# Pacing the loads of the first stage, and cutting two vector passes over w_out into pieces

## What was changed

The loads of the first stage are issued under waits: each waits until the load two before it has landed, so that at most one other is under way. The load of w_out moves from behind k of the second round to behind q of the second round. The column sums of w_out are taken in four pieces of 128 columns, two of them at the end of the last round of queries and two in the old place; `w_sum` moves to the space of p. The low part of w_out is taken in two halves, the second behind the first copy of `slot_outT`.

```diff
--- before.py
+++ after.py
@@ -110,7 +110,7 @@
         hT = [c_cat[:, 0:FC, :], mix[:, 0:1024].rearrange("p (c s) -> p c s", c=FC)]
         h_sb = mix[:, 1280:2304]
         slot_outT = mix[:, 2304:2816].rearrange("p (k r s) -> p k r s", k=KC, r=4)
-        w_sum = mix[:, 2304:2816]
+        w_sum = p_all[:, :, :, :].rearrange("p r a c -> p (r a c)")[:, 0:512]
         o_sb = [region[:, 6 * PLACE + 256 * n:6 * PLACE + 256 * (n + 1)] for n in range(2)]
 
 
@@ -750,25 +750,47 @@
             sp.dma_start(phi_sb, phi).then_inc(phi_in, 16)
             sp.dma_start(gl[:, :], g_ln).then_inc(g_in, 16)
             sp.dma_start(p_all[:, 1:ROUNDS, :, :], p[1:ROUNDS].rearrange("i p a n -> p i a n")).then_inc(p_in[1], 16)
+
+
+            sp.wait_ge(q_in[0], 16)
             load_k(1, 0)
+            sp.wait_ge(q_in[1], 16)
             load_k(1, 1)
+            sp.wait_ge(k_in[0], 16 * 2)
+            load_v(1)
+            sp.wait_ge(k_in[1], 16 * 2)
+            load_q(1, 0)
+            sp.wait_ge(v_in[1], 16 * 2)
+            load_q(1, 1)
+            sp.wait_ge(q_in[0], 16 * 2)
             sp.dma_start(wslots[:, 3, :], w_out).then_inc(w_out_in, 16)
-            load_v(1)
-            load_q(1, 0)
-            load_q(1, 1)
+            sp.wait_ge(q_in[1], 16 * 2)
             load_k(2, 0)
+            sp.wait_ge(w_out_in, 16)
             load_k(2, 1)
+            sp.wait_ge(k_in[0], 16 * 3)
             load_weights(1)
+            sp.wait_ge(k_in[1], 16 * 3)
             load_v(2)
+            arrived(sp, 1)
             load_q(2, 0)
+            sp.wait_ge(v_in[1], 16 * 3)
             load_q(2, 1)
+            sp.wait_ge(q_in[0], 16 * 3)
             load_k(3, 0)
+            sp.wait_ge(q_in[1], 16 * 3)
             load_k(3, 1)
+            sp.wait_ge(k_in[0], 16 * 4)
             load_weights(2)
+            sp.wait_ge(k_in[1], 16 * 4)
             load_v(3)
+            arrived(sp, 2)
             load_weights(3)
+            sp.wait_ge(v_in[1], 16 * 4)
             load_q(3, 0)
+            arrived(sp, 3)
             load_q(3, 1)
+            sp.wait_ge(q_in[0], 16 * 4)
             load_weights(4)
 
             sp.wait_ge(s1_done, 2 * ROUNDS)
@@ -1389,6 +1411,10 @@
                 merge_u(n)
                 accumulate(n)
 
+            def column_parts(n):
+                c = slice(P * n, P * (n + 1))
+                return nc.vector.reduce_sum(w_sum[:, c], wo_raw[:, :, c].rearrange("p c d -> p d c"), axis=AX.X)
+
             nc.vector.memset(ones[:, :], 1.0)
             for x in range(2):
                 nc.vector.memset(attn[x][:, :, 2 * P:2 * P + 1], 1.0)
@@ -1403,6 +1429,10 @@
             for j in range(-1, ROUNDS + 1):
                 if j == ROUNDS - 1:
                     last_queries()
+                    dve.wait_ge(wo_step, 1)
+                    dve.wait_ge(s1_done, 2 * ROUNDS)
+                    column_parts(0)
+                    column_parts(1)
                 else:
                     one_round(j)
 
@@ -1415,8 +1445,8 @@
             nc.vector.tensor_copy(slotT[:, :, :], ps[:, 6, P:2 * P].rearrange("p (k s) -> p k s", k=KC))\
               .then_inc(slotT_done, 1)
 
-            dve.wait_ge(wo_step, 1)
-            nc.vector.reduce_sum(w_sum, wo_raw.rearrange("p c d -> p d c"), axis=AX.X).then_inc(wo_step, 1)
+            column_parts(2)
+            column_parts(3).then_inc(wo_step, 1)
             dve.wait_ge(colsum, 1)
             nc.vector.scalar_tensor_tensor(wo_raw, ps[:, 7, :].unsqueeze(1).to_broadcast([P, FC, DM]), -1.0 / FF, wo_raw,
                                            ALU.mult, ALU.add)\
@@ -1425,10 +1455,15 @@
                 dve.wait_ge(hT_psum, gg + 1)
                 nc.vector.tensor_copy(hT[gg], ps[:, 4:6, :].rearrange("p a (c s) -> p (a c) s", c=4)).then_inc(hT_done, 1)
 
+            def low_w_out(c):
+                return nc.vector.tensor_tensor(wo_lo[:, c:c + 4, :], wo_raw[:, c:c + 4, :], wo_hi[:, c:c + 4, :].bitcast(F32),
+                                               ALU.subtract)
+
             dve.wait_ge(wo_hi_done, 1)
-            nc.vector.tensor_tensor(wo_lo[:, :, :], wo_raw, wo_hi[:, :, :].bitcast(F32), ALU.subtract)\
-              .then_inc(wo_step, 1)
+            low_w_out(0)
             for kc in range(KC):
+                if kc == 1:
+                    low_w_out(4).then_inc(wo_step, 1)
                 dve.wait_ge(soT_psum, kc + 1)
                 src = ps[:, 4 + kc % 2, 0:2 * (P + 16)].rearrange("p (n c) -> p n c", c=36)[:, :, 0:4]
                 nc.vector.tensor_copy(slot_outT[:, kc, :, :].rearrange("p r (n c) -> p r n c", c=4),
```

## What the kernel has to compute

```python
# q, k, v: (8, 8, 576, 64); p: (8, 8, 32, 64)
p_packed = sm_attn(p, k, v)                  # softmax(p k^T / 8) v
x = sm_attn(q, p_packed, p_packed)           # -> (4608, 512)
logits = x @ phi                             # (4608, 32)
slot_input = softmax(logits, axis=0).T @ x   # 8 experts of 4 slots
slot_out[e] = relu(slot_input[e] @ w1[e]) @ w2[e]      # w1: 8 x 512 x 1024, w2: 8 x 1024 x 512
x = softmax(logits, axis=1) @ slot_out
h = x @ w_in                                 # (4608, 1024)
solu = h * softmax(h, axis=1)
out = (solu - mean) / sqrt(var + 1e-6) * g_ln @ w_out  # (4608, 512)
```

## Baseline

| what | value |
|---|---|
| profiled execution, its own time | 415.99 us |
| its span | 414.2 us |
| busy: PE, DVE, ACT, POOL | 378.0, 275.8, 217.2, 110.7 us |
| DMA rate in 40 slices, GB/s, slices 1 to 19 (10.4 us each) | 291 399 399 408 390 415 392 414 401 404 406 373 152 273 396 409 408 145 2 |
| granted TensorE clock, share of full speed, 30 to 40 us and 40 to 50 us | 0.95, 0.88 |

### One profiled run, no edit

One profiled execution on the slowest core, in us unless ns is written; L12 is line 12 of the kernel. 1 busy time (PEld: TensorE's weight loads), 2 busy tenths in 40 slices (PEclk: granted clock), 3 DMA queues, 4 the chain that ended last, 5 costly groups with the idle time before them and its releaser, 6 DMA issues.

```text
span 414.2 us, 9764 instructions
## 1 busy us (share of the span) xinstructions
PE 378.0 (91%) x3638; PEld 278.4 (67%) x3638; DVE 275.8 (67%) x385; ACT 217.2 (52%) x362; POOL 110.7 (27%) x333
## 2 busy tenths in 40 slices
PE   6867888887988998888999999999999999999996
PEld 5644555554555336565887888888888888888885
DVE  2275497594784773207759878887888888788840
ACT  2526473482442014004767777666766676767641
POOL 0041415405240200001345332233233323332210
PEclk9998999998999999999999999999999999999999
DMA  7999999999993799930057665776666666666651
GB/s 291 399 399 408 390 415 392 414 401 404 406 373 152 273 396 409 408 145 2 24 180 253 207 221 211 254 250 205 225 220 240 212 216 220 238 215 216 216 191 51
DMA packets 48579, 111.20 MB, mean 268 GB/s; under 512 B 4128, under 2 KB 21664, under 8 KB 47392
## 3 DMA queue, kind: packets, MB, share of 16 engines
q1 hardware_dynamic: 48544, 110.71, 72.3%
HBM read 83.96 MB, written 26.74 MB: 267 GB/s over the span
## 4 chain that ended last, share of the span: by engine, by line
PE 72%; DVE 9%; issue 7%; ACT 7%; POOL 3%; DMA 1%; SPq 0%; ACTq 0%; POOLq 0%; DVEq 0%
PE ps L675 15%; PE ps L663 15%; PE ps L664 14%; PE ps L646 3%; PE ps L274 3%; PE ps L247 2%; PE ps L590 2%; PE ps L565 2%; PE ps L608 2%; PE ps L296 2%; DVE mix L1419 2%; POOL region L852 2%; ACT region L967 2%; DMA region<-k 1%; PE ps L258 1%
## 5 line engine op out<-in xcount | busy, mean ns | idle before, releaser
L663 PE MATMUL ps<-wo_hi,u_hi 128*128 128x512 f32 x288 | 112.2, 389 | 0.2 <-ACT u_hi L1122 0.2
L664 PE MATMUL ps<-wo_lo,u_hi 128*128 128x512 f32 x288 | 112.1, 389 | 0.0
L675 PE MATMUL ps<-wo_hi,u_lo 128*128 128x512 f32 x288 | 71.4, 390 | 0.9 <-DVE u_lo L1474 0.9
L675 PEld LDWEIGHTS ps<-wo_hi,u_lo 128*128 128x128 f32 x288 | 53.9, 188 | 12.5 <-DVE u_lo L1474 1.4
L663 PEld LDWEIGHTS ps<-wo_hi,u_hi 128*128 128x128 f32 x288 | 54.0, 188 | 11.8 <-ACT u_hi L1122 0.6
L664 PEld LDWEIGHTS ps<-wo_lo,u_hi 128*128 128x128 f32 x288 | 54.1, 188 | 11.2
L1445 DVE TENSOR_REDUCE st<-ps 128x1 f32<-128x1024 f32 x36 | 43.9, 1222 | 25.5 <-PE ps L646 25.5
L1135 ACT ACTIVATE wslots<-ps,st 128x1024 f32<-128x1024 f32 x36 | 40.2, 1117 | 30.8 <-DVE st L1445 30.8
L1140 ACT ACTIVATE wslots<-wslots,st 128x1024 f32<-128x1024 f32 x36 | 41.5, 1152 | 20.0 <-POOL st L928 19.9
L1455 DVE SCALAR_TENSOR_TENSOR wslots<-ps,wslots 128x1024 f32<-128x1024 f32 x36 | 44.1, 1224 | 9.2 <-ACT wslots L1135 4.8
L1474 DVE TENSOR_TENSOR u_lo<-wslots,u_hi 128x1024 fp32r<-128x1024 f32 x33 | 40.1, 1214 | 6.0 <-ACT u_hi L1128 6.0
(11 more groups left out here) (154 smaller groups left out, 537.6 us busy)
## 6 DMA issues: line engine op xcount, KB each, us to landing
u_dram<-wslots SPq DMA_DIRECT2D x33, 512.0 KB, 2.8
wslots<-u_dram SPq DMA_DIRECT2D x132, 128.0 KB, 2.7
region<-w SPq DMA_DIRECT2D x8, 2048.0 KB, 12.3
wslots<-w SPq DMA_DIRECT2D x6, 2048.0 KB, 15.7
region<-k SPq DMA_DIRECT2D x8, 1152.0 KB, 13.9
region<-q SPq DMA_DIRECT2D x8, 1152.0 KB, 20.2
out<-wslots SPq DMA_DIRECT2D x36, 256.0 KB, 2.3
region<-v SPq DMA_DIRECT2D x4, 1280.0 KB, 15.9
```

The costliest lines, as they stand in the source:

```text
L663: nc.tensor.matmul(ps[:, bank, :], u_hi[buf][:, fc, :], wo_hi[:, fc, :], start=fc == 0, stop=False)
L664: nc.tensor.matmul(ps[:, bank, :], u_hi[buf][:, fc, :], wo_lo[:, fc, :], start=False, stop=False)
L675: last = nc.tensor.matmul(ps[:, bank, :], u_lo[buf][:, fc, :], wo_hi[:, fc, :], start=False, stop=fc == FC - 1)
```

## Forecast, written ahead of the run

The prediction saw TensorE hardly waiting for loads except v in round 1, and in the second stage for the column sum and a copy. 416.4 - 2.0 - 1.7 = 412.7 us, range 410.3 to 415.2.

## On the chip

Change in run time: -0.38%.

The changed kernel took 0.9962 of the time of the kernel before (95% interval 0.9945 to 0.9979), with medians of 415.62 and 416.57 us over 20 runs each. The ratio is not that of the medians: these give 0.9977, and the means (415.30 and 416.77 us) 0.9965, both inside the interval. Against 416.4 us the ratio is 1.6 us less, where 3.7 us had been forecast. The profiled execution took 414.25 us (before 415.99), its span was 412.5 us (before 414.2).

What follows compares the result with a forecast made beforehand.

Steps and rivals of the forecast that it cites:

- the largest term: First stage, round 1: with w_out's load behind v, v lands in time; 2.2 us saved, taken as 2.0.
- The step that failed: Round 1: VectorE's sums and GpSimd's normalising queue behind the packed matmuls, so 2.2 us should reach the stage's end.
- the 1.1 us of waiting and 1.1 us of slow matmuls: Round 1: TensorE's wait for v and its slower 80 packed matmuls, both to go once v lands in time.
- Pacing, counted as nothing: First-stage loads: one more 1.15 MB load under way covers the gap, later loads land well before use; 0 us.
- The danger that the prediction named: First stage: two loads under way run dry, rate falls some 5%, q and v late; about 418 us, slower 0.06.
- The pieces: Second stage: column sum in pieces gives 0.9 us, low part of w_out in halves 0.8 more.

## Afterwards

### Why the prediction missed: the largest term was wrong, and under half of the gain came

The forecast was 412.7 us: 2.0 us from moving w_out's load behind v and q, nothing from pacing the loads, 1.7 us from taking the two passes over w_out in pieces. The change made the kernel faster, but by 1.6 us (ratio 0.9962, 0.9945 to 0.9979), not 3.7.

**The main cause: in round 1 of the first stage the next limit behind v was a block of TensorE's own instructions, and it came at the same time whether v was early or late.** With the move alone the kernel took 1.0006 of the time before (0.9990 to 1.0022), where 0.995 had been forecast. There v was in time and the packed matmuls began at 37.19 us in place of 38.89; then TensorE stood still for 3.35 us in the midst of 40 equal matmuls and went on at 43.20, where it had gone on at 43.37 before. The instruction packet stands in the same quarter of a microsecond, from 40.75 us, in both traces, and in all seven traces with this stop TensorE goes on 2.5 to 2.7 us after its packet. The step that failed is that the 1.1 us of waiting and 1.1 us of slow matmuls "should reach the end of the stage": both were saved where they stood, but they were slack in front of another late arrival. The trace of before gave the hint: at this very place it shows a stop of 0.50 us that is put down to nothing.

**The saved wait came back as a longer stop, and the clock paid again.** In the changed kernel the stop was 3.07 us. TensorE stood still from 40.66 us; the granted clock was 1.00 up to 42 us and 0.50 (1.2 of 2.4 GHz) from 43 to 49. From 40 to 50 us it was 0.66 in the mean, where it had been 0.88. The 40 packed matmuls behind the stop took 1.45 us in place of 0.90. The query logits of round 1 so began at 53.62 us, 1.61 us later than before, where 2 us earlier had been forecast. With hardly any load under way around this place (a kernel that leaves out most of the next queries, and holds back later loads) the stop was 1.08 us, the clock stayed at 1.00, and these logits began at 48.28 us. When in the changed kernel w_out's load alone was put back, it took 0.9947 (0.9922 to 0.9972): no gain by the move shows with paced loads either, and whether it costs a little is inside the intervals.

**Pacing, counted as nothing, gained 2.7 us alone.** With the waits between loads as the only edit the ratio was 0.9936 (0.9916 to 0.9957). Beside the other edits they gave 0.9 us (0.9984 to 0.9962 with move and pieces, 0.9969 to 0.9947 with the pieces), which neither pair shows clear of its noise. So the whole change, 1.6 us less, cannot be told from the pieces alone, 1.3 us less. The kernel became faster, as forecast, through the pieces and perhaps through the pacing, and not through the largest term; so far as the pacing helped, that was luck. What the traces do show is that paced loads let instruction blocks come sooner: the block behind the one of the long stop came 2.9 to 3.3 us after TensorE went on, 3.7 to 3.9 without pacing and 1.0 with the queue quiet. Two stops in round 2, of 1.02 to 1.31 and 0.16 to 0.71 us in the four traces with unpaced loads, are down to 0.23 us in all in the three with paced ones, a third in round 3, of 0.29 to 1.82 us, is gone from these three. In the changed kernel round 2 took 25.55 us in place of 27.30. Not every stop shrank: with pacing and pieces one in round 2 was 1.29 us, 0.20 before, and the longest of the kernel before, 2.31 us in round 3, was 2.61 us in the changed kernel, and between 2.0 and 2.6 in all seven that load everything.

The danger that the prediction named, loads that run dry and come late, was real in part. Pacing lowered the rate to 341 to 374 GB/s in five of the first eleven slices. In the changed kernel v and q still came before TensorE in all rounds, but in the trace with pacing alone v of round 2 was 1.04 us late and its 80 packed matmuls took 2.83 us. That trace is of an execution 1.2 us above the median of its kernel, so why pacing gives 2.7 us alone, and whether it gives less in company, is open. Open too is why the block of the long stop took until 38.25 us with the loads all but absent (DMA share 0.16 from 36 us on); there it stood 2.75 us sooner than in the changed kernel, about 1 us of which is that TensorE was itself sooner.

The Trainium skill, in "Runtime: NRT & Kernel Launch", section "Instruction fetch mechanics", says that an engine's instructions come in blocks of 16 KiB, 256 instructions, over a DMA queue of the sequencer's own. The trace agrees on the size (25 packets, 0.41 MB), and nearly on the spacing: between the stops at 43.37 and 49.91 us of the kernel before lie 123 matmuls and as many weight loads, 246 instructions, beside those that a profile does not count as busy. The same section calls the cost of a border "mostly hidden"; here it was up to 3.35 us, and the measurement decides. The Trainium skill, in "DMA: Bandwidth & Descriptors", section "Queues, rings and completion order", has each engine take turns between its queues, a packet at a time; no run here can show the turns themselves, only that blocks came later with loads under way.

**The pieces: right in mechanism, 1.7 us forecast, 1.3 us measured.** With the column sum and the low part of w_out in pieces and all else as before, the ratio was 0.9969 (0.9947 to 0.9991), 1.3 us, and the second stage took 48.06 us in place of 49.15; in the changed kernel it took 47.95. The column sum no longer holds TensorE (0.92 us before, none after), and the first matmuls of w_in times `slot_outT` (L608) came 26.49 us after the slots' inputs began to be used (L565) in place of 28.24: 1.75 us, as forecast. About 0.5 us was lost at one more border: in the last but one of these groups the stop that waits for nothing visible grew from 0.52 to 1.03 us. The seven traces that load everything agree: 1.03 to 1.07 us in the four with the pieces, 0.19 to 0.52 in the three without. What is won in front of a border is lost in it here too, on a smaller scale.

### What to carry to other kernels

Before counting a removed wait as gained, look behind it for the next thing that arrives by its own clock. Here it was an instruction block that came late, and it could be seen in the profile before: a stop in the midst of equal, independent matmuls, at the same instruction in each run, with "issue" beside it. What is won in front of such a stop is lost in it. In this kernel the instruction blocks came later the more loads were under way, and with a shallower queue of loads the kernel took less time although the rate fell; that the first is the whole reason of the second is not shown. And when several edits go in together, time each alone: here one gave nothing, and the one counted as harmless gave the most.

### What the runs showed that was not expected

- TensorE stopped for up to 3.35 us at fixed places of its program, and at the one in round 1 it went on 2.5 to 2.7 us after the packet of the block. With 3 full fp32 matmuls fewer at the start three of the places moved by 6 matmuls of the trace, which shows each such matmul twice.
- An instruction packet of 16.4 KB took about 1.1 us of DMA engine time (27.1% of sixteen engines in 0.25 us).
- With the queue quiet, the next block's packet stood at 41.75 us, 1.0 us after TensorE had passed the border at 40.76; with loads under way it stood at 47.25 us, 3.9 us after 43.37 (before), and at 47.00, 3.3 us after 43.73 (changed).
- Single executions of these kernels spread more than the differences sought: 412.54 to 417.97 us for the changed kernel, 415.34 to 418.49 for the one before. The profiled execution is one draw of them, and the stops differ from trace to trace, mostly by up to half a microsecond, at one place in round 3 by 1.5 us among kernels with unpaced loads (0.29 us before, 1.82 us with move and pieces).
